# Delta-rule attention, ELU network and top-2 experts on one core: fetch order ahead of the gate columns, and products with a zero state left out

**Profiler page.** One profiled execution on the slowest core, in us unless ns is written; L12 is line 12 of the kernel. 1 busy time (PEld: TensorE's weight loads), 2 busy tenths in 40 slices (PEclk: granted clock), 3 DMA queues, 4 the chain that ended last, 5 costly groups with the idle time before them and its releaser, 6 DMA issues.

```text
span 1209.0 us, 29207 instructions
## 1 busy us (share of the span) xinstructions
PE 1131.4 (94%) x11644; PEld 1077.9 (89%) x11644; DVE 649.0 (54%) x1556; ACT 460.6 (38%) x1047; POOL 357.2 (30%) x378
## 2 busy tenths in 40 slices
PE   5486989989799999999999999999999999999996
PEld 3385878777699999999999999999999999999996
DVE  4845877857346564655656566632535253534342
ACT  1123656558433333343333334422424242433331
POOL 4294589335300201202021010323232222222233
PEclk9999989999899999999999999999999999999998
DMA  6630434593599501101011010553424242424221
GB/s 128 156 110 13 108 94 124 130 302 83 207 372 360 191 34 47 40 20 40 20 47 40 14 62 22 186 187 98 168 71 168 71 167 62 167 73 171 65 75 53
DMA packets 81963, 137.31 MB, mean 114 GB/s; under 512 B 10922, under 2 KB 69906, under 8 KB 80570
## 3 DMA queue, kind: packets, MB, share of 16 engines
q1 hardware_dynamic: 67850, 87.97, 24.7%
q0 software_dynamic: 12992, 28.75, 7.5%
q10 hardware_dynamic: 1008, 18.97, 4.2%
HBM read 81.96 MB, written 53.77 MB: 112 GB/s over the span
## 4 chain that ended last, share of the span: by engine, by line
PE 72%; DVE 1%; issue 0%; ACT 0%; POOL 0%; ACTq 0%; POOLq 0%
PE ps_x L1323 17%; PE ps_x L1413 17%; PE ps_h L1312 17%; PE ps_h L1391 17%; PE ps_r L1371 2%; PE ps_r L1362 1%; DVE hg L1730 0%; ACT hg L1521 0%; POOL out_dram L1278 0%; DVE w_parts L1693 0%; DVE x_raw L1723 0%; DVE xg L1578 0%; ACT xg L1458 0%; PE ps_r L1340 0%; ACT yT_d L1539 0%
## 5 line engine op out<-in xcount | busy, mean ns | idle before, releaser
L1413 PE MATMUL ps_x<-hg,w_parts 128*128 128x400 f32 x1152 | 230.2, 346 | 0.0
L1323 PE MATMUL ps_x<-w_parts,hg 128*128 128x400 f32 x1152 | 229.7, 345 | 0.0
L1312 PE MATMUL ps_h<-xg,w_parts 128*128 128x384 f32 x1152 | 223.5, 339 | 3.6 <-DVE xg L1578 3.6
L1391 PE MATMUL ps_h<-xg,w_parts 128*128 128x400 f32 x1116 | 220.6, 345 | 1.1 <-DVE w_parts L1693 1.1
L1312 PEld LDWEIGHTS ps_h<-xg,w_parts 128*128 128x128 f32 x1152 | 205.2, 189 | 6.4 <-issue 3.9
L1323 PEld LDWEIGHTS ps_x<-w_parts,hg 128*128 128x128 f32 x1152 | 209.7, 188 | 0.0
L1391 PEld LDWEIGHTS ps_h<-xg,w_parts 128*128 128x128 f32 x1116 | 202.7, 188 | 4.0 <-issue 3.1
L1413 PEld LDWEIGHTS ps_x<-hg,w_parts 128*128 128x128 f32 x1152 | 206.0, 188 | 0.0
L1730 DVE SCALAR_TENSOR_TENSOR hg<-ps_h,hg 128x400 fp32r<-128x400 f32 x128 | 73.5, 574 | 242.9 <-ACT hg L1521 242.4
L1258 POOL DMA_INDIRECT xs_scratch<-x,rows_now x48 | 49.5, 1030 | 394.3 <-DVE rows_now L1667 294.8
L1521 ACT ACTIVATE hg<-ps_h 128x400 fp32r<-128x400 f32 x128 | 64.6, 504 | 254.9 <-PE ps_h L1391 250.6
(11 more groups left out here) (170 smaller groups left out, 1335.5 us busy)
## 6 DMA issues: line engine op xcount, KB each, us to landing
xs_scratch<-pads SPq DMA_DIRECT2D x2, 5502.0 KB, 42.2
x_rows<-xs_scratch SPq DMA_DIRECT2D x17, 614.1 KB
kqT<-in_kqT_dram SPq DMA_DIRECT2D x48, 192.0 KB, 4.0
carried<-in_w_dram ACTq DMA_DIRECT2D x3, 3072.0 KB
w_raw<-in_w_dram ACTq DMA_DIRECT2D x3, 3072.0 KB
xs_scratch<-pads SPq DMA_DIRECT2D x6, 1375.5 KB, 16.5
inversion<-in_w_io_dram SPq DMA_DIRECT2D x4, 1536.0 KB, 12.8
out_dram<-pads SPq DMA_DIRECT2D x1, 4800.0 KB, 30.9
```

What stands on the lines that cost most here:

```text
L1312: mm = nc.tensor.matmul(ps_h[f % 2][:, 0:TB], wi[:, a, k, f * P:(f + 1) * P], xr[:, b, k, :], start=(i == 0), stop=(i == len(passes) - 1))
L1323: mm = nc.tensor.matmul(ps_x[t][:, 0:DG], act_r[:, f % RING, a, t * P:(t + 1) * P], wo[:, b, f, :], start=(f == 0 and i == 0), stop=(f == ...
L1391: mm = nc.tensor.matmul(ps_h[f % 2][:, 0:TR], w1, xg[:, b, k, :], start=(m == 0), stop=(m == len(passes) - 1))
L1413: mm = nc.tensor.matmul(ps_y[k][:, 0:TR], w2r[i][:, a, s, k * P:(k + 1) * P], hg[:, s % RING, b, :], start=(s == 0 and m == 0), stop=(s == ...
```

**Timings so far.**

| | before |
|---|---|
| median of 3 runs | 1208.85 us (1207.05 to 1212.16) |
| profiled execution: own time, span | 1210.8 us, 1209.0 us |
| TensorE matmul busy (share of the span) | 1131.4 us (94%) |
| VectorE busy | 649.0 us (54%) |
| ScalarE busy | 460.6 us (38%) |
| GpSimd busy | 357.2 us (30%) |
| granted TensorE clock, mean | 0.989 |

**Reference program.**

```python
def _attn_ref(q, k, v, beta):                  # B, H, S, D = 4, 8, 768, 48
    k_n = k / (np.linalg.norm(k, axis=-1, keepdims=True) + 1e-06)
    state = np.zeros((B, H, D, D))
    for t in range(S):
        kt, vt, bt = (k_n[:, :, t], v[:, :, t], beta[:, :, t, None])
        y[:, :, t] = np.einsum('bhd,bhde->bhe', q[:, :, t], state)
        v_old = np.einsum('bhde,bhd->bhe', state, kt)
        state = state + bt[:, :, :, None] * np.einsum('bhd,bhe->bhde', kt, vt - v_old)
    return y
def reference(...):
    x = attention outputs as 3072 tokens x 384
    x = ELU(x @ w_in) @ w_out                  # 384 -> 2048 -> 384
    return top-2 of 8 experts on x             # gates: x @ w_gate, x @ w_noise; experts 384 -> 1024 -> 384
```

**Modification.** SyncE fetches the gate and noise weights and the 16 pieces of the output weights right behind the keys for the last diagonal blocks. The fetches of keys and queries for chunks 2 to 5, of keys for chunks 0 to 3 and of values for chunks 2 and 3 now stand behind them. For chunks 0 to 3 `keys_on_state`, `right_side` and the state's half of `outputs` are left out; the first solve of such a chunk waits for GpSimd's scaled values instead, and the waits of the later chunks count from chunk 4. VectorE's elimination of the first group is one stretch. (`B` is 4.)

```diff
@@ SyncE
                 load_kT(i)
+            sp.dma_start(wgn, w_gn).then_inc(wgn_loaded, 16)
+            for f in range(FT1):
+                if f >= 2:
+                    sp.wait_ge(wo_turned_ps, f - 1)
+                sp.dma_start(wo_in[:, f % 2], w_io[:, WI_COLS + f * D:WI_COLS + (f + 1) * D]).then_inc(wo_loaded[f % 2], 16)
             sp.wait_ge(kqT_cleared, DEEP)
             for n in range(2, DEEP):
                 load_kqT(n)
...
                 load_v(n)
-            sp.dma_start(wgn, w_gn).then_inc(wgn_loaded, 16)
-            for f in range(FT1):
-                if f >= 2:
-                    sp.wait_ge(wo_turned_ps, f - 1)
-                sp.dma_start(wo_in[:, f % 2], w_io[:, WI_COLS + f * D:WI_COLS + (f + 1) * D]).then_inc(wo_loaded[f % 2], 16)
@@ TensorE
             def keys_on_state(n):
-                if n >= B:
-                    pe.wait_ge(state_updated[n % 2], (n - B) // 2 * 2 + 2)
-                if n >= 2:
-                    pe.wait_ge(rhs_ready[n % 2], n // 2)
+                pe.wait_ge(state_updated[n % 2], (n - B) // 2 * 2 + 2)
+                if n >= B + 2:
+                    pe.wait_ge(rhs_ready[n % 2], (n - B) // 2)
             def solve(n, i):
                 if i == 0:
-                    pe.wait_ge(rhs_ready[n % 2], n // 2 + 1)
+                    if n < B:
+                        pe.wait_ge(vn_ready, n + 1)
+                    else:
+                        pe.wait_ge(rhs_ready[n % 2], (n - B) // 2 + 1)
             def outputs(n):
-                    for h in range(2):
+                    for h in range(2 if n >= B else 0):
                         nc.tensor.matmul(ps_y[heads(h), p * P:(p + 1) * P], state[n % B][:, p, h * DH:(h + 1) * DH],
                                          kqT[n % DEEP][:, p // QP, 1, p % QP, :], start=True, stop=False)
                     for h in range(2):
                         mm = nc.tensor.matmul(ps_y[heads(h), p * P:(p + 1) * P], x[n % KEPT][:, 2 * p + h, :],
-                                              lq[n % KEPT][:, 2 * p + h, 1, :], start=False, stop=True)
+                                              lq[n % KEPT][:, 2 * p + h, 1, :], start=(n < B), stop=True)
             pe.wait_ge(gate_taken, 1)
-            for n in range(2):
-                keys_on_state(n)
             for m in range(PAIRS + 1):
...
-                if more:
+                if more and a + 2 >= B:
                     keys_on_state(a + 2)
...
+                if more and b + 2 >= B:
                     keys_on_state(b + 2)
@@ VectorE
             def right_side(n):
-                dve.wait_ge(ks_done[n % 2], n // 2 + 1)
+                dve.wait_ge(ks_done[n % 2], (n - B) // 2 + 1)
-            eliminate(dve, nc.vector, 0, 0, range(PREPARED, RIGHT_SIDES))
-            for n in range(2):
-                right_side(n)
-            eliminate(dve, nc.vector, 0, 0, range(RIGHT_SIDES, BLK - 1))
+            eliminate(dve, nc.vector, 0, 0, range(PREPARED, BLK - 1))
...
+                if more and a + 2 >= B:
+                    right_side(a + 2)
                 if more:
-                    right_side(a + 2)
                     mask_products(b + 2, 0)
+                if more and b + 2 >= B:
                     right_side(b + 2)
```

More of the change, by code:

```diff
@@ L60 @@
 PREPARED = 12
-RIGHT_SIDES = 26
 POOL_COLUMNS = ((1, 0, 14),), ((1, 14, 21),), ((1, 21, 28),), ((1, 28, 31), (2, 0, 3)), ((2, 3, 12),), ((2, 12, 19),), ((2, 19, 26),), ((2, 26, 31),)
@@ L851, in update_state @@
                 dve.wait_ge(y_done, n + 1)
-                dve.wait_ge(ks_done[n % 2], n // 2 + 1)
+                if n >= B:
+                    dve.wait_ge(ks_done[n % 2], (n - B) // 2 + 1)
                 at = n % 2 * NP * DH
```

**Effect.** Change in run time: -0.67%.

| | before | after |
|---|---|---|
| median, taken side by side | 1209.28 us (9 runs) | 1200.87 us (9 runs, 1195.91 to 1205.18) |
| ratio after / before | | 0.9933, 95% interval 0.9909 to 0.9956 |
| profiled execution: own time, span | 1210.8 us, 1209.0 us | 1205.05 us, 1203.2 us |
| TensorE matmul busy | 1131.4 us | 1126.6 us |
| first solve of the pairs starts at | 105.4 us | 91.9 us |

The kernel is 8.4 us faster, inside the forecast range and 6.4 us short of its point. The profiled execution of the changed kernel lies at the slow end of its own runs, so stretches are compared here, not only ends.

A forecast was written before the change was run, and what follows sets the result against it. The prediction took the first solve, at 105.4 us, to be bound by VectorE's wait for products TensorE issues behind the gate columns. Its terms, 12.5 + 5 - 3, gave 14.5 us: 1194.5 us forecast, range 1189 to 1202 us.

The forecast's parts named there:

- VectorE's stand-still: Elimination before the first solve: VectorE idles 21.2 us from 75.7 us, its two subtractions waiting for TensorE's products.
- leaving out the two subtractions: Before the first solve: VectorE's tail runs under the gate columns, so the solve starts at 96.5 us, 9 us earlier.
- the earlier weight fetch: TensorE's wait for output weights: up to 4.1 us removed, 3.5 us counted, so pairs start 12.5 us earlier in all.
- together I estimate 5 us: Inside the pairs: 32 zero-state key products and the state's half of four outputs go, 5 us, TensorE's queue nearly full.
- that costs about 3 us: Chunk 2's values land late; GpSimd scales values 4 at 121.6 to 122 us, VectorE wants them at 119: about 3 us.
- 12.5 + 5 - 3: Whole kernel: earlier pairs' start, plus products left out inside the pairs, less the late values' cost: 14.5 us gained.
- The rival to slower: In the pairs: GpSimd's delay not absorbed, second and third groups' inverses late, 1213 us; chance of slower 0.03.

**Why the prediction was right in direction and 6 us too hopeful.**

**The main cause, as forecast: VectorE's stand-still is gone.** Before, VectorE waited 21.2 us, in the middle of the inversion, for products of keys with a zero state that TensorE made only behind the gate columns; the first solve of the pairs came at 105.4 us. In the changed kernel it comes at 91.9 us, 13.5 us earlier (90.7 us in a second trace). The prediction said 12.5: 9 from leaving out the two subtractions and 3.5 from the earlier weight fetch, which took TensorE's wait for output weights from 4.1 to 0.4 us. Each half of the change was also run alone. Leaving out the products gave 8.55 us (first solve at 96.84 us, kernel 1200.2 us against 1212.2 us before), and the weight fetch gave 4.85 us (100.54 us, 1204.8 us against the same 1212.2 us). The two add up to 13.4 us. (In time the weight fetch alone gave 7.4 us, 4.2 to 9.0, more than its 4.85 us at the first solve; the time to the right side of chunk 4 was shorter there as well, by 1.7 us, as TensorE's products reached full rate sooner.)

**A term that was too large: "together I estimate 5 us" for the products left out inside the pairs.** These products took TensorE about 5.4 us before (1.9 us for keys with the state, 0.9 us for the outputs of each of four chunks), and the prediction passed nearly all of it on to the time, as if TensorE's queue were full there. It is not quite: solve, ScalarE's copy, couple and VectorE's subtraction wait for one another, and part of what is left out only lengthens a gap. With the products left out and the fetches in their old order, the stretch from the first solve to the right side of chunk 4 took 28.3 us against 29.8 us before, and the next, to the right side of chunk 6, 18.3 us against 18.96 us: 2.2 us in all. In the changed kernel the first of these stretches took 29.4 us, 1.0 us of it VectorE's wait for GpSimd. Putting the state's half of the outputs back, with the values of chunks 2 and 3 fetched ahead of the weights, lengthened the two stretches by 1.2 and 0.7 us; in time no difference could be measured (1196.07 us with that half, 1196.66 us without it).

**A term that was too small, with half of the path missing: "that costs about 3 us" for the values fetched late.** The prediction had the chain up to GpSimd: its values land late, it stands still (14.0 us in the trace), and the values of chunk 4 are scaled at 120.3 us. It said that VectorE would then wait some 3 us at the right side of chunk 4; it waited 1.0 us in one trace and 2.0 us in another. A second path went through SyncE, and the prediction did not follow it. SyncE waits for the scaling of chunk 4 before it fetches the values of chunk 6, and the keys and queries of chunk 6 stand behind those in its list. TensorE waited 4.4 us for them in one trace and 1.5 us in the other, and the granted clock fell to 0.56 behind the longer wait. From the right side of chunk 4 to that of chunk 6 the changed kernel took 24.4 and 20.7 us; with the values of chunks 2 and 3 fetched ahead of the weights, 18.3 us and no wait for data. With only the values of chunks 6 and 7 moved behind the keys and queries, which leaves GpSimd late, the wait for data was gone too (18.2 and 19.2 us), but in the second of these traces VectorE still waited 1.1 us for GpSimd. So the late values cost 7.1 us in the first trace of the changed kernel, most of it by SyncE's queue, and 4.4 us in the second, about half of it so.

In the Trainium skill, the page "DMA: Bandwidth & Descriptors", section "Anatomy of one DMA — SWDGE (gpsimd) path", says that DMA engines do not wait on semaphores, and that the wait is done by the issuing sequencer before the transfer is handed on. The trace agrees: the outputs of chunk 0, for which the keys and queries of chunk 6 have to wait, were formed at about 110.7 us, and the fetch was issued at 126.1 us, after a wait that concerned other data. Where that wait was out of the way, the fetch was issued 2.0 to 4.2 us behind those outputs, as the store of the outputs of chunk 0 stands ahead of it.

**The sum, redone at the right side of chunk 6.** In the first trace of the changed kernel the start of the pairs gave 13.5 us and the products about 2 us, and 7.1 us were given back; this right side came 8.4 us earlier (145.7 us, not 154.1). In the second trace it was 14.7 and about 2, less 4.4 us; it came 12.4 us earlier (141.7 us). The prediction had 12.5 + 5 - 3. In time the changed kernel was 8.4 us faster in the first comparison and 11.6 us in the second (1198.9 us against 1210.5 us). How much the late values cost in time is settled only roughly: against the kernel that fetches them early, 2.3 us when both stood beside the same runs of before (1198.9 and 1196.7 us), and 9.2 us between the gains of separate comparisons (8.4 and 17.6 us). That the point forecast came within 3 to 6 us owes something to luck, as a larger start made up for part of the two misses.

**The moved fetches, as they were placed, bought nothing that can be measured.** With the products left out and the old fetch order the kernel was 12.0 us faster than before; with the new order as well, 8.4 and 11.6 us. What the weights gained at the first solve, 4 to 5 us, the late values took back. With only the fetches of the values of chunks 2 and 3 put ahead of the weights again, the kernel was 17.6 us faster than before in one comparison and 13.9 us in another.

**The rival to slower did not come.** GpSimd's idle time did absorb its delay as far as the second and third groups' inverses go: no wait for them shows in the pairs, and GpSimd scales the values of chunks 6 and 7 at 134.6 us, 2.5 us earlier than before.

**What to carry to other kernels.**

When fetches are moved back in a queue that an engine issues in order, follow two chains: the consumer that gets its data late, and the queue itself, wherever a later fetch waits on that consumer. A fetch that is needed soon should not stand behind one whose wait hangs on a slow engine. An idle wait of 21 us in one engine's row was worth 8.5 us, up to the next bound, which here was the gate columns; 5.4 us of products taken from an engine that is 90% busy in the pairs, but waits there for two others, were worth about 2 us.

**What the runs showed of the hardware.**

At the pairs' start TensorE's products ran at half their later rate while the granted clock read 1.00 (94 to 104 us in the changed kernel, where TensorE's products filled 8.62 of the 10 us). The same sixteen products (48x64 of the keys with 48x256 of keys and queries) took 1.97 us and later 1.08 us. The slow phase varied from one execution to the next: the last such group at 1.97 us began at 113.8 us before, at 100.3 us in the changed kernel, at 105.5 and at 94.9 us in two traces of one and the same kernel, the changed one with the values of chunks 2 and 3 fetched ahead of the weights. In those two traces the right side of chunk 4 came at 121.6 and 118.7 us. So a difference of 3 us at one point of single traces shows no effect of an edit by itself; stretches with equally long slow phases can be compared. In the Trainium skill, the page "TensorE: Matmul & The Clock Gate", section "What's actually happening", says that the number of slow matmuls at a start varies between runs of one kernel, and section "Seeing it yourself" warns that the traced clock events can be unreliable; both agree with these rows.

The granted clock fell behind waits of TensorE of quite different length: to 0.56 (130 to 136 us) behind 4.4 us in one trace of the changed kernel, to 0.59 (122 to 126 us) behind 2.1 us in the other, and to 0.58 (154 to 160 us) behind 1.9 and 1.3 us in the kernel before.

Fetches of 192 KB of keys and queries took about 5.4 us from request to product where TensorE was waiting for them (126.1 to 131.5 us), against a median of 3.8 us from issue to landing over the kernel. A second wait for such a fetch, near 249 to 268 us behind the 6 MB of network weights, came and went between executions of the same kernels: 1.5 us before, 3.1 us and none in two traces of the changed kernel, 1.5 and 2.7 us with the early values. No edit goes with it, so it is not counted as an effect of the change.
